# Scores of a slot made behind its product with V and its turns, and copied behind the turned block

## The diff under test

On TensorE, the block that makes the scores of a slot moves from the front of the slot to a place behind the product with V, the spread of the reciprocals, the turns of the finished tile and the turns of queries or keys; dense work still comes last. On ScalarE, the copy of the scores now comes behind the threshold step and the copy of the turned block in every slot; before, it stood first in odd slots. One wait is added: the first turn of keys in slot 0 waits until the operands turned at the start are read out.

```diff
 # ScalarE
             def batch(g):
                 for s in range(SLOTS):
-                    if s % 2:
-                        copy_scores(stage(g, s, 0))
-
                     w = s - FIRST_SPLIT if g == 0 else -1
...
                         act.copy(pT[:, m % 2, 0:cols], tB[:, 0:cols]).then_inc(p_copied, 1)
 
-                    if s % 2 == 0:
-                        copy_scores(stage(g, s, 0))
+                    copy_scores(stage(g, s, 0))
 
                     if what:
                         copy_qk(what)
...
 # TensorE, turn_qk
                 if n > 0:
                     pe.wait_ge(qk_copied, COPIED_BY[n])
+                if n == len(FIRST_TURNS):
+                    pe.wait_ge(qk_low, LOW_BY[n])
...
 # TensorE, batch
                 for s in range(SLOTS):
-                    got = stage(g, s, 0)
-                    if got:
...
-                        ins.then_inc(scores_done, 1)
                     for hf, m, n in products_at(g, s):
...
                         ins.then_inc(p_turned, 1)
                     if what:
                         turn_qk(what)
+                    got = stage(g, s, 0)
+                    if got:
...
+                        ins.then_inc(scores_done, 1)
                     for unit, of in dense_units(g, s):
                         dense(unit, of)
```

More of the change, by code:

```diff
@@ L1453, in batch @@
                         turn_qk(what)
+                    got = stage(g, s, 0)
+                    if got:
+                        _, m, n = got
+                        u = UNIT[m]
+                        if m in BEGIN:
+                            pe.wait_ge(qk_low, low_through(("q", g, u)))
+                            if u < PAIRS:
+                                pe.wait_ge(qk_low, low_through(("k", g, u, 2)))
+                        if n > 0:
+                            pe.wait_ge(scores_copied, n)
+                        group, cols = q_cols(m)
+                        heads = [(TILE[m] % 2, cols)]
+                        if TILE[m] == MIXED:
+                            heads = list(enumerate(MIX_AT))
+                        for c, cols in enumerate(halves(m)):
+                            n = 0
+                            for qx in (q_both, q_low):
+                                for a, at in heads:
+                                    ins = pe.matmul(sB[:, c, 0:cols.stop - cols.start], qx[:, group, at],
+                                                    keys[:, u % PAIRS, a, cols],
+                                                    start=n == 0, stop=n == 2 * len(heads) - 1)
+                                    n += 1
+                        ins.then_inc(scores_done, 1)
                     for unit, of in dense_units(g, s):
```

## What the kernel has to compute

```python
scores = scale * np.matmul(q, k.transpose(0, 1, 3, 2))
kth = np.partition(scores, -top_k, axis=-1)[..., -top_k:-top_k + 1]
mask = scores >= kth
scores = np.where(mask, scores, -1000000000.0)
scores = scores - np.max(scores, axis=-1, keepdims=True)
attn = np.exp(scores)
attn = attn / (np.sum(attn, axis=-1, keepdims=True) + 1e-09)
return np.matmul(attn, v)
...
x = attn_out as (2304, 512)
x = (x @ w_a * (x @ w_b)) @ w_out
# then, per token: relu(x @ w1[e]) @ w2[e], times the gate of its best expert e
```

## Where the time went without the edit

| | |
|---|---|
| median of 3 runs | 1260.19 us (1258.74 to 1262.23) |
| the profiled execution | 1257.1 us, span 1255.2 us |
| PE busy | 1172.6 us (93%) |
| DVE busy | 902.8 us (72%) |
| ACT busy | 743.0 us (59%) |
| POOL busy | 680.0 us (54%) |
| chain that ended last, PE's share | 84% |

### Profiler output for the unedited kernel

How to read it: one execution, slowest core, us unless ns; L and a number is a source line. 1 busy time by engine, 2 the same in 40 slices (tenths; PEclk the granted TensorE clock), 3 DMA queues, 4 the chain that set the end, 5 groups by cost and what they waited for, 6 DMA issues and landing times.

```text
span 1255.2 us, 23932 instructions
## 1 busy us (share of the span) xinstructions
PE 1172.6 (93%) x8096; PEld 1036.5 (83%) x8096; DVE 902.8 (72%) x1998; ACT 743.0 (59%) x1651; POOL 680.0 (54%) x714
## 2 busy tenths in 40 slices
PE   4666799999999999999999999999999999998998
PEld 2455699899799899889989979999777888887886
DVE  7999999999999998998999998600661554334400
ACT  5778788777688777778777667622114343433342
POOL 4766666545556545465655544521116776667833
PEclk9968899999999999999999999999989999999999
DMA  5232122411241321131141123051245234454100
GB/s 138 64 93 57 30 72 60 107 34 23 72 106 30 91 66 35 42 101 48 50 106 33 28 63 84 6 181 72 78 153 185 85 116 176 178 180 163 39 10 12
DMA packets 156405, 102.50 MB, mean 82 GB/s; under 512 B 86717, under 2 KB 135869, under 8 KB 156288
## 3 DMA queue, kind: packets, MB, share of 16 engines
q1 hardware_dynamic: 148784, 84.77, 23.4%
q0 software_dynamic: 4000, 11.28, 2.5%
q10 hardware_dynamic: 3504, 4.93, 1.1%
HBM read 91.50 MB, written 11.27 MB: 82 GB/s over the span
## 4 chain that ended last, share of the span: by engine, by line
PE 84%; ACT 3%; POOL 3%; issue 3%; DVE 2%; POOLq 1%; ACTq 0%; DVEq 0%; SPq 0%
PE mB L1337 24%; PE mB L1350 14%; PE oB L1414 7%; PE sB L1569 7%; PE mB L1569 6%; PE sB L1391 6%; PE tB L1450 6%; PE mB L1574 3%; PE sB L1574 3%; PE tB L1609 2%; PE oB L1435 1%; PE tB L1291 1%; PE mB L1360 1%; DVE e_lo L924 1%; PE oB L1561 1%
## 5 line engine op out<-in xcount | busy, mean ns | idle before, releaser
L878 DVE MAX8 top<-work 128x8 f32<-128x576 f32 x432 | 304.1, 746 | 0.0
L690 POOL TENSOR_TENSOR score<-score,under 128x576 f32<-128x576 f32 x144 | 185.5, 1288 | 104.8 <-ACT under L1162 104.2
L1337 PE MATMUL mB<-x_hi,w_hi 128*128 128x256 f32 (+1 forms) x768 | 235.7, 307 | 3.6 <-POOL x_lo L731 2.1
L1337 PE MATMUL mB<-x_hi,w_lo 128*128 128x256 f32 (+1 forms) x768 | 228.4, 297 | 0.0
L1337 PE MATMUL mB<-x_lo,w_hi 128*128 128x256 f32 (+1 forms) x768 | 228.3, 297 | 0.0
L890 DVE MATCH_REPLACE8 work<-top,work 128x576 f32<-128x576 f32 x288 | 211.8, 743 | 0.0
L1350 PE MATMUL mB<-hT,wo 128*128 128x256 f32 (+1 forms) x768 | 195.1, 406 | 0.0
L1350 PEld LDWEIGHTS mB<-hT,wo 128*128 128x128 f32 x768 | 142.0, 190 | 35.1
L923 DVE CAST e_hi<-e_raw 128x4096 fp32r<-128x4096 f32 x16 | 48.4, 3026 | 162.2 <-SPq L663 114.7
L725 POOL TENSOR_TENSOR hT<-hT,b_sb 128x256 f32<-128x256 f32 (+1 forms) x96 | 78.9, 823 | 133.0 <-ACT b_sb L1101 132.1
L1337 PEld LDWEIGHTS mB<-x_hi,w_hi 128*128 128x128 f32 x768 | 146.7, 191 | 4.2 <-issue 2.5
(11 more groups left out here) (183 smaller groups left out, 2407.8 us busy)
## 6 DMA issues: line engine op xcount, KB each, us to landing
e_raw<-in_moe_w_dram SPq DMA_DIRECT2D x16, 2048.0 KB, 11.7
wo<-in_moe_w_out_dram SPq DMA_DIRECT2D x32, 768.0 KB, 4.9
vsb<-in_v_dram SPq DMA_DIRECT2D x64, 128.0 KB, 2.5
qraw<-in_q_dram SPq DMA_DIRECT2D x63, 64.0 KB, 2.1
kraw<-in_k_dram SPq DMA_DIRECT2D x31, 128.0 KB, 2.5
rows_dram<-yrow ACTq DMA_DIRECT2D x15, 256.0 KB, 2.1
hT<-in_moe_w_a_dram SPq DMA_DIRECT2D x12, 256.0 KB, 3.6
hT<-in_moe_w_b_dram SPq DMA_DIRECT2D x12, 256.0 KB, 2.9
```

The lines of the kernel that those rows point to most:

```text
L690: pool.tensor_tensor(tile_scores(m), tile_scores(m), under[:, :], ALU.subtract).then_inc(masked, 1)
L878: ins = dve.max(best8, src)
L1337: ins = pe.matmul(bank[:, 0:size], ww[:, w, kk, at], x[:, kk, 0:size], start=n == 0, stop=n == 3 * KD - 1)
```

## Expected

The prediction took VectorE's search to pace batch 0 of attention and TensorE the later batches. It summed 1260.2 + 4.4 (start) + 5 (query turns) = 1270 us, between 1260.5 and 1281.

## Timing with the edit

The edit cost 0.87% of the run time.

| | before | after |
|---|---|---|
| median of 4 runs, us | 1260.89 (1258.74 to 1262.23) | 1270.20 (1269.56 to 1271.06) |
| the profiled execution, us | 1257.1 (span 1255.2) | 1271.06 (span 1268.9) |
| PE busy, us | 1172.6 | 1170.3 |
| DVE busy, us | 902.8 | 904.0 |
| ACT busy, us | 743.0 | 740.2 |

The change makes the kernel slower: the ratio of after to before is 1.0087, with a 95% interval of 1.0072 to 1.0102. The profiled execution of before was a quick one of its kind, so the two profiled executions lie 14.0 us apart and the medians 9.3. Busy times hardly move. What grows is waiting.

The account below looks back on a forecast made before the run.

Parts of the forecast that it names:

- VectorE and then TensorE set the pace, so gains are small and waits count: Attention: VectorE's search paces batch 0, TensorE later batches; almost no gain there, and new waits count on the pacing engine.
- The start: Slot 1, batch 0: scores copied behind a weight rounding, VectorE starts at about 18.5 us, 4.4 us late, handed on.
- The slots that turn queries: Batches 1 to 3: about 1 us on each of five or six wide query turns, 5 us together.
- narrower cases: Half a dozen narrower cases besides the wide query turns may add one or two us.
- VectorE gets odd tiles later, but has slack: Later batches: VectorE gets each odd tile some 2.6 us later in a slot, but has slack there.
- The other end: Batch 0: TensorE's waits for score copies vanish, the start is caught up before dense work, 1257 us; chance of faster 0.09.
- The sum: Whole kernel: 1260.2 + 4.4 for the start + 5 for query turns = 1270 us.

Follow-up runs that it names:

- the kernel with both repairs: Changed kernel with batch 0's slots 0 and 1 as before, and scores copied behind the exp in batches 1 to 3's odd query or key slots: 1258.54 us.

## Looking back

### Why the prediction was right in its time, and less so in its terms

I had forecast 1270 us, between 1260.5 and 1281; 1270.20 was measured. The main cause of the outcome is the new place of ScalarE's copy of the scores in odd slots, which had stood first. It costs in two places. In slots that turn queries or keys it lies between the copy of the turned block and the rounding of the queries, and so it lengthens the chain to the exp: in the traces 7.8 of the 13.3 us that the kernel is late when attention ends. With the copy behind the exp in these slots alone, that loss was gone and the kernel took 1.0039 times the time of the kernel before, in place of 1.0087. At the start of the kernel the copy lies behind the wait for the first weight piece. That is worth about 3 of the other 5.5 us; 2.0 to 2.7 us of batch 0 stayed when the start was put back, and no run takes them away. A kernel with ScalarE's new order alone took 1273.29 us. The changed kernel with the copy taken out of both places took 1258.54 us, beside 1258.82 us before.

- **VectorE and then TensorE set the pace, so gains are small and waits count.** Right. The move of TensorE's scores gained nothing that can be measured, once the copies were repaired.
- **The start: VectorE begins on the second tile at about 18.5 us, 4.4 us late, and this is handed on.** The place and the size were right: it began at 18.66 us, 4.54 us late. That all of it is handed on was wrong. With slots 0 and 1 put back the kernel took 1267.16 us, 1.0072 times the kernel before in place of 1.0087, which the noise doesn't tell apart. Its trace was 2.8 us less late when batch 1 began; two traces with the start put back were 2.7 and 2.0 us late there, three without it 4.9 to 6.5 us. With the start put back, two waits of 1.11 and 0.77 us appear on the tiles of slots 3 and 5; the late start had hidden them. What else batch 0 loses balances differently than I thought. Before, VectorE waited 2.45 us at 83.22 us for a late exp. In the changed kernel that wait is gone, and its lateness falls from 5.1 to 2.7 us there; it then grows again to 6 us by the end of batch 0, mostly in a tiny instruction that is told of below.
- **The slots that turn queries: TensorE asks 0.91 us early, the exp comes 0.3 us late, about 1 us on five or six slots, 5 us in all, and one or two for narrower cases.** This is the step that failed, in its size and in its reason. It is 0.6 us at nine places, 0.3 to 0.4 us at six more, and with small ones 7.8 us in all. The 0.91 us were read between two starts; they contain 0.22 us of waiting, and four score matmuls really take TensorE about 0.54 us of its stream, as they start some 0.12 to 0.15 us apart. More than that, TensorE's side cancels out. It hands the turned queries over earlier by the scores it no longer makes first, and ScalarE's chain starts earlier with it, by 0.53 to 0.54 us against the dense products around it. What is left is the length of that chain. From the copy of the turned block to the exp it was 495.01 - 491.79 = 3.22 us and is 3.82 us: 0.60 us more, the copy of the scores, and the size of the step. I had counted this copy as 0.3 us and as a side effect. One of the two narrow query turns of a batch, four roundings in place of six, loses 0.6 us like the wide ones, since there TensorE waits on the spread by GpSimd, which follows the same rounding. At the other narrow one, and where keys are turned, the step is 0.3 to 0.4 us: there TensorE had shown no wait of over 0.15 us before, so slack seems to take up part of the 0.6 us.
- **VectorE gets odd tiles later, but has slack.** Right. With the copy behind the exp it waited up to 2.77 us for such a tile in the slot shown, and the later batches lost nothing.
- **The other end: TensorE's waits for copies of scores vanish in batch 0 and the start is caught up, 1257 us.** It didn't happen. They do vanish, but VectorE sets the pace there. TensorE's move helps only in this, that a kernel with ScalarE's new order and TensorE's old one is 3.5 us later still in batch 0.
- **The sum.** 4.4 + 5 = 9.4 us against 9.3 us between the medians. In the traces the later batches alone lose more than I had given them, and the profiled executions lie 14.0 us apart since that of before was quick. The sum had 4.4 us for the start, of which about 3 can be shown, and 5 us for the later batches, which lost 7.8. The agreement to the microsecond is partly luck.

### What to carry to other kernels

An engine that works in order and serves two chains per slot is itself a place where one chain waits on the other. Before moving a copy, list what stands behind it until the next result that the pacing engine needs, and add its length there, less any slack that the pacing engine has there; shifts of the pacing engine that also shift the start of that chain cancel. And look at the first slots by themselves: a move behind a one-time wait for a transfer costs that wait in full at its place, and what later slots give back has to be read from a trace.

### What the runs showed of the hardware

I hadn't expected an addition on 128x2 elements, VectorE's L859, to take anything from 0.16 to 2.40 us. In the timeline of the kernel before it is short; in that of the kernel after, which comes second here, one of them takes 1.15 us and ends with an instruction of GpSimd:

```profile
114.99 0.16 DVE L859 TENSOR_SCALAR rec<-den 128x2 f32<-128x2 f32 x1
```

```profile
96.56 1.27 POOL L764 TENSOR_TENSOR w_lo<-hT,w_hi 128x512 fp32r<-128x512 f32 x1
...
96.72 1.15 DVE L859 TENSOR_SCALAR rec<-den 128x2 f32<-128x2 f32 x1
```

GpSimd's instruction ends at 97.83 us by these rows and this one at 97.87. In both traces, all 47 cases of L859 over 0.3 us began while a TENSOR_TENSOR or COPY of GpSimd ran. 45 of them ended 0.02 to 0.03 us after it, and two, which began under a COPY, as long after the TENSOR_TENSOR that followed it. The long waits count as busy time. The Trainium skill, page "SBUF — State Buffer", section "SBUF: two separate sides", says that VectorE in some modes and GpSimd share a pair of ports under an exclusive lock, and whichever comes second is blocked for the whole instruction. The trace agrees, with these cases. The same line is held or not by its width: its form on 128x1 elements, 16 in each trace, never took over 0.16 us, though 13 of the 32 began with over 0.3 us of a GpSimd TENSOR_TENSOR still to run, as this one of the kernel before:

```profile
737.33 2.42 POOL L731 TENSOR_TENSOR x_lo<-xT,x_hi 128x1024 fp32r<-128x1024 f32 x1 [3.90 <-ACT x_hi L1125]
...
738.09 0.15 DVE L859 TENSOR_SCALAR rec<-den 128x1 f32<-128x1 f32 x1
```

Of the additions on 128x2 that began with so much left, only three took under 0.3 us, and these began within 0.01 us of GpSimd's instruction.

From VectorE's start on the 15th tile of batch 0 to its start on the first tile of batch 1, its 13 additions of L859 (nine on 128x2, four on 128x1) took 3.05 us before and 6.19 us after, and it lost 3.36 us on that stretch. In the kernel with both repairs they took 6.08 us, and it lost 3.25 us. So this accounts for why VectorE is late again there, by how its instructions fall against GpSimd's, and for what the two repairs leave in batch 0. No run took GpSimd's work away to prove it.
